# Whole fp32 probabilities and values in eight first-phase attention pairs of an attention plus two-MLP kernel

## The diff under test

Pairs 4 to 11 are worked as pairs 0 to 3 are: both heads' probabilities are kept whole in fp32 (one buffer of 2 x 576 columns), the pooled values are kept whole, with 64 columns of zeros between the two heads, and four fp32 products put both heads' results in the two halves of one bank, which one ScalarE copy takes to the staging buffer. The steps lo0, lo1, add0 and add1 go, and so do the three GpSimd operations that made the values' low parts. The four sums of x move from GpSimd to VectorE. The loads of a pair's keys, queries and values are issued at the steps scores, sub and norm of the pair before, and GpSimd pools the next pair's keys at exp and no longer at norm. `FIRST_TURNS` has a new table.

```diff
-    (2, 2, 3, 5, 5, 6, 6, 9, 10, 11, 11, 12, 13),
-    (9, 10, 11, 12, 12, 15, 15, 17, 17, 19, 19, 20, 21),
-    (17, 18, 19, 20, 20, 22, 22, 24, 25, 26, 26, 27, 27),
-    (25, 26, 27, 27, 27, 30, 30, 31, 32, 33, 33, 36, 36),
-    (67, 68, 68, 68, 70, 71, 71, 72, 73, 75, 75, 76, 77),
-    (75, 76, 76, 77, 78, 80, 80, 82, 82, 83, 83, 84, 84),
-    (83, 84, 85, 86, 86, 87, 87, 88, 88, 91, 91, 93, 94),
-    (91, 92, 94, 94, 94, 96, 96, 98, 98, 99, 99, 100, 101),
+FIRST_NAMES = ("scores", "sub", "exp", "sum", "norm", "turn0", "turn1", "values")
+    (2, 2, 3, 4, 5, 7, 11, 16),
+    (11, 11, 11, 11, 14, 17, 19, 21),
+    (19, 19, 20, 21, 22, 24, 25, 27),
+    (28, 28, 30, 30, 30, 34, 36, 37),
+    (64, 66, 67, 68, 69, 71, 72, 76),
+    (73, 73, 75, 77, 78, 80, 83, 87),
+    (83, 84, 85, 86, 87, 91, 92, 93),
+    (94, 94, 95, 96, 96, 98, 99, 100),
...
-        steady_first = dict(even, vp=vp[0:SP, :], pT_hi=pT_hi[0:SP, :], pT_lo=pT_lo[0:SP, :])
+        steady_first = dict(even_first, vp=vp_first[0:SP, :])
...
+        def x_done(t, e=1):
+            return t - PAIRS + 1 if t < FIRST_PAIRS else FIRST_PAIRS - PAIRS + 2 * (t - FIRST_PAIRS) + e + 1
...
-                if turn == ("exp" if t + 1 < FIRST_PAIRS else "turn0"):
+                if t + 1 < FIRST_PAIRS:
+                    if turn == "scores":
+                        load_k(t + 1)
+                    elif turn == "sub":
+                        load_q(t + 1)
+                    elif turn == "norm":
+                        load_v(t + 1)
+                elif turn == "turn0":
                     load_k(t + 1), load_q(t + 1)
-                elif turn == ("values0" if t + 1 < FIRST_PAIRS else "fetch"):
+                elif turn == "fetch":
                     load_v(t + 1)
...
-                if t < PAIRS:
+                if t < FIRST_PAIRS:
                     pooled = buf["vp"].rearrange("p (x d) -> p x d", d=D)[:, 0:3:2, :]
                     nc.gpsimd.tensor_tensor(pooled, v3[:, :, 0, :], v3[:, :, 1, :], ALU.add).then_inc(v_used, 1)
                     return
...
-            for op in XCOMBOS:
-                first_xsum(op)
...
+                    elif t >= FIRST_PAIRS:
+                        pe.wait_ge(x_summed, x_done(t, 0))
                     elif t >= PAIRS:
-                        pe.wait_ge(x_summed, 2 * (t - PAIRS) + 1)
+                        pe.wait_ge(phi_ready, 2 * t + 1)
...
-                    dst = buf["pT"][:, e * S:(e + 1) * S] if t < PAIRS else buf["pT_hi"]
+                    dst = buf["pT"][:, e * S:(e + 1) * S] if t < FIRST_PAIRS else buf["pT_hi"]
...
                 elif turn == "values":
                     act.wait_ge(pv_done, values_done(t, 1))
+                    if t >= PAIRS:
+                        if t >= PAIRS + 2:
+                            act.wait_ge(x_stored, (t - PAIRS - 1) * DMA)
+                        nc.scalar.activation(halves(x_stage(t)), acc(bank, HB), ACT.Copy).then_inc(x_summed, 1)
+                        return
...
             def x_slot(ph, op):
                 xlo(ph, op)
-                if ph == 0:
-                    return
-                if op == 0:
+                if op == (0 if ph else 3):
                     xsum(ph, 1)
                     xsum(ph, 4)
                 elif op == 1:
```

More of the change, by code:

```diff
@@ L229, in schedule @@
         for slots in pairs:
-            for slot, name in zip(slots, TURN_NAMES):
+            for slot, name in zip(slots, FIRST_NAMES if s < 0 else TURN_NAMES):
                 table.setdefault((s, slot), []).append((name, t))
@@ L316, in build @@
         kp = sb("kp", [P, 2 * SP])
+        vp_at = nc.sbuf_base
         vp = sb("vp", [P, 4 * D], F32R)
@@ L342, in build @@
         spare = [over(f"x_stage{n}", xc_lo_at, SPARE_AT + n * S, [S]) for n in range(2)]
+        vp_first = over("vp_first", vp_at, 0, [3 * D])
         probs_odd = over("probs_odd", xc_hi_at, SPARE_AT, [GROUPS * SP])
-        vp_other = over("vp_other", xc_hi_at, SPARE_AT + GROUPS * SP, [4 * D], F32R)
+        vp_other = over("vp_other", xc_hi_at, SPARE_AT + GROUPS * SP, [3 * D])
         def x_stage(t):
@@ L406, in build @@
                        (t_ps, a_ps[1], b_ps, a_ps[1]), (t_ps, t_ps, a_ps[0], t_ps))
-        steady_first = dict(even, vp=vp[0:SP, :], pT_hi=pT_hi[0:SP, :], pT_lo=pT_lo[0:SP, :])
+        steady_first = dict(even_first, vp=vp_first[0:SP, :])
         steady_odd = dict(steady_first, probs=probs_odd[:, :], vp=vp_other[0:SP, :])
-        steady = dict(steady_first, k_stage=v_stage[:, 0:S])
+        steady = dict(even, k_stage=v_stage[:, 0:S], vp=vp[0:SP, :], pT_hi=pT_hi[0:SP, :], pT_lo=pT_lo[0:SP, :])
         def buffers(t):
@@ L452, in build @@
         v_used = sem("v_used")
+        v_zeroed = sem("v_zeroed")
         f_sum = sem("f_sum")
@@ L511, in values_done @@
         def values_done(t, e):
-            return t + 1 if t < PAIRS else PAIRS + 2 * (t - PAIRS) + e + 1
+            return t + 1 if t < FIRST_PAIRS else FIRST_PAIRS + 2 * (t - FIRST_PAIRS) + e + 1
+        def x_done(t, e=1):
+            return t - PAIRS + 1 if t < FIRST_PAIRS else FIRST_PAIRS - PAIRS + 2 * (t - FIRST_PAIRS) + e + 1
         def plain_split(q, n):
@@ L563, in build @@
         down_banks = ((a_ps[1], b_ps, a_ps[0], t_ps), (b_ps, a_ps[0], a_ps[1], t_ps))
-        def x_operands(ph, op):
-            x, y, z, w = [quad(x_of(ph), HALVES[ph // 2], i) for i in range(4)]
-            return {1: (y, x, x), 4: (w, y, y), 2: (w, x, x), 6: (z, x, x)}[op]
         block = ctx.enter_context(nc.Block())
@@ L653, in store_x @@
             def store_x(t):
-                sp.wait_ge(x_summed, 2 * (t - PAIRS) + 2)
+                sp.wait_ge(x_summed, x_done(t))
                 sp.dma_start(xa_dram[:, t % PAIRS, t // PAIRS * S:(t // PAIRS + 1) * S], x_stage(t)
@@ L658, in attention @@
             def attention(turn, t):
-                if turn == "add1":
+                if turn == ("values" if t < FIRST_PAIRS else "add1"):
                     store_x(t)
@@ L738, in pool_values @@
                 v3 = buf["v_stage"].rearrange("p (e o d) -> p e o d", e=2, o=POOL)
-                done = 2 * min(t, PAIRS) + 4 * max(0, t - PAIRS)
+                done = 2 * min(t, FIRST_PAIRS) + 4 * max(0, t - FIRST_PAIRS)
                 halve(v3[:, :, 0:4, :], v3[:, :, 4:8, :], v_partial, done + 1)
@@ L745, in pool_values @@
                     pool.wait_ge(pv_done, values_done(before(t), 1))
-                if t < PAIRS:
+                if PAIRS <= t < PAIRS + 2:
+                    pool.wait_ge(v_zeroed, 2)
+                if t < FIRST_PAIRS:
                     pooled = buf["vp"].rearrange("p (x d) -> p x d", d=D)[:, 0:3:2, :]
@@ L760, in attention @@
                     pool_values(t)
-                elif turn == ("norm" if t + 1 < FIRST_PAIRS else "turn0") and t + 1 < JOBS:
+                elif turn == ("exp" if t + 1 < FIRST_PAIRS else "turn0") and t + 1 < JOBS:
                     pool_keys(t + 1)
@@ L768, in _ @@
                     pool_values(n)
[L769 to L777, removed]
+            for buf in (steady_first, steady_odd):
+                nc.gpsimd.memset(buf["vp"][:, D:2 * D], 0.0).then_inc(v_zeroed, 1)
             pool_keys(PAIRS)
@@ L799, in attention @@
                     elif t > PAIRS:
-                        pe.wait_ge(x_summed, (t - PAIRS) * 2)
+                        pe.wait_ge(x_summed, x_done(t - 1))
                     elif t == 3:
@@ L838, in attention @@
                         pe.wait_ge(v_used, t + 1)
-                    pe.wait_ge(plo_ready, 2 * (t - PAIRS) + e + 1)
+                    pe.wait_ge(plo_ready, 2 * (t - FIRST_PAIRS) + e + 1)
                     for n in range(2):
@@ L890, in plain_down @@
                     if k == 3:
-                        pe.wait_ge(x_summed, 2 * sum(FIRST_UP[:layer + 1]))
+                        pe.wait_ge(x_summed, sum(FIRST_UP[:layer + 1]))
                     else:
@@ L1038, in attention @@
                     act.wait_ge(pv_done, values_done(t, e))
-                    if e == 0 and t > PAIRS + 1:
-                        act.wait_ge(x_stored, (t - PAIRS - (t < FIRST_PAIRS)) * DMA)
+                    if e == 0:
+                        act.wait_ge(x_stored, (t - PAIRS) * DMA)
                     nc.scalar.activation(halves(x_stage(t)[mine]), acc(bank, HB)[other], ACT.Copy).then_inc(x_part, 1)
@@ L1360, in attention @@
                     mine = slice(e * D, (e + 1) * D)
-                    dve.wait_ge(x_part, 2 * (t - PAIRS) + e + 1)
+                    dve.wait_ge(x_part, 2 * (t - FIRST_PAIRS) + e + 1)
                     nc.vector.tensor_tensor(halves(x_stage(t)[mine]), acc(bank_t, HB)[mine], halves(x_stage(t)[mine]),
                                             ALU.add).then_inc(x_summed, 1)
-                elif turn == "values":
+                elif turn == "values" and t < PAIRS:
                     ops = slice(t // 2 * 2, t // 2 * 2 + 2)
@@ L1489, in xsum @@
             def xsum(ph, op):
```

(4 more changed lines are left out.)

## What the kernel has to compute

```python
# q, k, v: batch 8, heads 8, seq 576, head_dim 64
k_p = k.reshape(B, H, Sp, 8, D).mean(axis=3)      # Sp = 72
v_p = v.reshape(B, H, Sp, 8, D).mean(axis=3)
scores = scale * np.matmul(q, k_p.transpose(0, 1, 3, 2))
attn = softmax(scores)                            # sum + 1e-9
x = np.matmul(attn, v_p)                          # -> (4608, 512)
h = np.maximum(x @ w_in, 0.0)                     # 512 -> 2048
x = (s * h * h + b) @ w_out                       # 2048 -> 512
h = x @ w_in2
out = (h * sigmoid(h)) @ w_out2
```

## Baseline

| | before |
|---|---|
| median of 3 runs | 1610.84 us (1605.7 to 1612.11) |
| profiled execution, its own time | 1607.96 us |
| profiled execution, span | 1606.2 us |
| TensorE busy (PE) | 1570.3 us, 98% |
| VectorE busy (DVE) | 1029.9 us, 64% |
| ScalarE busy (ACT) | 857.3 us, 53% |
| GpSimd busy (POOL) | 266.4 us, 17% |
| granted TensorE clock, mean | 0.994 |
| first-phase slots, in the trace | about 39 to 302 us |

### One profiled run, no edit

The page is one execution under the profiler, slowest core; times in us unless marked ns, Lnnn a source line. Parts: engine busy times, 40 slices in busy tenths (PEclk is TensorE's granted clock), DMA queues, the critical chain, the costliest instruction groups (busy, mean ns, idle before and its releaser), DMA issues.

```text
span 1606.2 us, 19982 instructions
## 1 busy us (share of the span) xinstructions
PE 1570.3 (98%) x7890; PEld 1338.5 (83%) x7890; DVE 1029.9 (64%) x976; ACT 857.3 (53%) x892; POOL 266.4 (17%) x285
## 2 busy tenths in 40 slices
PE   8989989899999999999999999999999999999999
PEld 7889989788888888888888888888888888888887
DVE  5878788746774588457855784377537833664364
ACT  4575576466445644575455544664445446544442
POOL 4331142312311122011402330002010000000000
PEclk9999999999999999999999999999999999999999
DMA  6878989766566567566556676555555765555554
GB/s 190 320 270 341 357 316 346 288 230 215 186 210 214 194 221 283 204 209 207 203 203 205 216 251 250 200 196 202 195 204 177 252 240 195 192 190 195 193 189 167
DMA packets 106843, 365.96 MB, mean 228 GB/s; under 512 B 11264, under 2 KB 17408, under 8 KB 104704
## 3 DMA queue, kind: packets, MB, share of 16 engines
q1 hardware_dynamic: 101440, 355.51, 63.0%
q10 hardware_dynamic: 5312, 9.18, 1.6%
HBM read 288.23 MB, written 76.41 MB: 227 GB/s over the span
## 4 chain that ended last, share of the span: by engine, by line
PE 87%; DVE 5%; ACT 3%; issue 1%; POOL 1%; DMA 1%; SPq 0%; ACTq 0%; POOLq 0%; DVEq 0%
PE a_ps L969 21%; PE a_ps L947 21%; PE b_ps L947 16%; PE b_ps L969 15%; PE a_ps L876 2%; PE t_ps L843 2%; PE a_ps L898 2%; PE t_ps L811 2%; PE t_ps L832 1%; DVE w_sum L1390 1%; PE b_ps L876 1%; POOL v_stage L719 1%; PE t_ps L898 1%; DMA v_stage<-vP 1%; PE b_ps L898 1%
## 5 line engine op out<-in xcount | busy, mean ns | idle before, releaser
L1473 DVE TENSOR_TENSOR sp_lo<-gq,sp_hi 128x2016 fp32r<-128x2016 f32 (+1 forms) x104 | 188.8, 1828 | 142.6 <-ACT sp_hi L1156 142.4
L947 PE MATMUL a_ps<-xc_hi,ring 128*128 128x504 f32 x1024 | 275.3, 391 | 0.0
L969 PE MATMUL a_ps<-sp_hi,ring 128*128 128x504 f32 x1024 | 274.5, 390 | 0.0
L719 POOL TENSOR_TENSOR v_stage<-v_stage 72x128 f32<-72x128 f32 (+4 forms) x128 | 139.0, 1086 | 791.4 <-DMA v_stage<-vP 459.9
L947 PEld LDWEIGHTS a_ps<-xc_hi,ring 128*128 128x128 f32 x1024 | 193.0, 188 | 39.6
L969 PEld LDWEIGHTS a_ps<-sp_hi,ring 128*128 128x128 f32 x1024 | 192.3, 188 | 40.1
L1156 ACT ACTIVATE sp_hi<-gq 128x2016 fp32r<-128x2016 f32 (+1 forms) x104 | 153.9, 1495 | 106.0 <-PE b_ps L969 57.7
L947 PE MATMUL b_ps<-xc_hi,ring 128*128 128x504 f32 x768 | 206.1, 390 | 0.0
L969 PE MATMUL b_ps<-sp_hi,ring 128*128 128x504 f32 x768 | 205.7, 389 | 0.0
L947 PE MATMUL a_ps<-xc_lo,ring 128*128 128x504 f32 x512 | 178.8, 395 | 0.0
L969 PE MATMUL a_ps<-sp_lo,ring 128*128 128x504 f32 x512 | 169.9, 394 | 0.0
(11 more groups left out here) (195 smaller groups left out, 2322.3 us busy)
## 6 DMA issues: line engine op xcount, KB each, us to landing
ring<-w_dram SPq DMA_DIRECT2D x448, 512.0 KB, 3.2
w_dram<-w_stage SPq DMA_DIRECT2D x32, 1024.0 KB, 5.5
w_dram<-ring SPq DMA_DIRECT2D x48, 512.0 KB, 5.4
w_raw<-weights SPq DMA_DIRECT2D x16, 1024.0 KB, 5.9
v_stage<-vP SPq DMA_DIRECT2D x30, 288.0 KB
q_sb<-qT SPq DMA_DIRECT2D x29, 288.0 KB, 4.1
out<-yb ACTq DMA_DIRECT2D x15, 504.0 KB, 5.5
gq<-xa_dram SPq DMA_DIRECT2D x3, 2016.0 KB, 10.4
```

The source lines that it names most:

```text
L719: nc.gpsimd.tensor_tensor(left, left, right, ALU.add).then_inc(partial, 1)
L947: last = nc.tensor.matmul(bank[:, half, 0:th], ring[:, place_of(n), at:at + P], xc_of((xc_hi, xc_lo, xc_hi)[way], th)[:, j, k, :], start=( ...
L969: last = nc.tensor.matmul(bank[:, m, 0:th], ring[:, place_of(n), at:at + P], split_of((sp_hi, sp_lo, sp_hi)[way], th, turn, 2 * c + half), ...
L1473: nc.vector.tensor_tensor(dst, src, hi, ALU.subtract).then_inc(dlo_ready, 1)
```

## Timing with the edit

The kernel now needs 1.3% less time.

| | before | after |
|---|---|---|
| median | 1608.27 us (4 runs, 1603.02 to 1612.11) | 1587.51 us (4 runs, 1585.87 to 1589.46) |
| ratio | | 0.9874, 95% interval 0.9839 to 0.9908 |
| span of the profiled execution | 1606.2 us | 1587.7 us |
| first product of the first phase to first product of the next | 38.75 to 303.45 us: 264.7 us | 39.09 to 285.93 us: 246.8 us |

The kernel is 1.26% faster, some 20 us. The two profiled executions differ by 18.5 us in span, and 17.9 us of that lie between the first product of slot 0 and the first product of the next phase. Their slots begin 0.3 us apart, so nothing ahead of the slots explains the gain.

A forecast was written before the change was run, and what follows sets the result against it. It took a chain of waits passing between TensorE, ScalarE and VectorE to bound the first 300 us. 13 us of lost time gone less 5.5 us of added TensorE work gave 7.5 us gained: 1603.5 us, range 1595 to 1612.

The forecast's parts named there:

- VectorE is relieved of 19 us, and part of the waits goes with it: First phase: VectorE loses 24 us of steps, gains 4.8 us for sums of x; part of TensorE's waits goes too.
- TensorE pays 5.5 us: Eight pairs' fp32 products: 1.94 us a pair against 1.5 split; at least 3.6, up to 7 us more, 5.5 taken.
- 22 us are lost ahead of 302 us beyond products and attention work, and 13 of them go: TensorE ahead of 302 us: estimated 22 us lost beyond products and attention work, 13 us of it expected to go.
- The rest stays, since ScalarE's copies, exponentials and table changes between them remain on the chain: First phase: lost time beyond the 13 us stays, because this ScalarE work remains on the chain of waits.
- The way to the other side: First phase: TensorE's 7 us simply added, waits only renamed, sums hold up VectorE; about 1619 us; slower by over 0.5%: 0.08.

The follow-up runs named there:

- the method alone: Whole fp32 probabilities and values with both heads in one bank, put into the kernel before with old slots, loads, pooling order and GpSimd sums: 1599.38 us, ratio 0.9951.

## Looking back

### Why the prediction was right in its direction and wrong in its size

It forecast 1603.5 us with a range of 1595 to 1612; the measured median is 1587.5 us, with a ratio of 0.9874 (0.9839 to 0.9908), about 20 us gained where 7.5 were forecast.

**The main cause of the gain.** TensorE's waits between 30 and 330 us fell from 23.4 to 6.3 us, and it took two things together. With whole fp32 probabilities and values alone, on the old slots, the kernel took 0.9951 of the time before (1599.4 against 1607.4 us): the low parts and additions no longer stand between transposes, products and the next use of the bank (the PSUM bank that the pair's two heads share). With the new slots put under it (and the loads and the sums of x moved) it is 0.9874; with all but the new slots it is 0.9942. So the new slots are worth about 11 us by the ratios (0.9874 / 0.9942 = 0.993). That size is loose: the two intervals together leave some 4 to 17 us (an estimate), and the single traces give 5.5 us (the shortest of nine runs with all but the new slots) and 10.6 us (the longest of four with the method alone). Under the old method the new slots, with its eight later steps placed between them in the one way that was tried, made the kernel 0.35% slower (1.0035): slots 0 to 31 won 5.5 us, slots 32 to 63 and 96 to 127 lost 6.3 and 4.6, and TensorE waited 17.2 us for low parts and additions instead of 8.0.

**Where it was won.** Slots 0 to 31 went from 77.8 to 64.9 us, 66.7 with the method alone; slots 64 to 95 went from 73.6 to 65.1 us, but 75.1 with the method alone and 73.3 with all but the new slots. In the old slots, with the method alone, TensorE there waited 7.5 us for normalized probabilities and for a bank that the scores borrow from the MLP products; no removal of low parts could end that. The new slots do two things that no run separates: they move the steps in time, and, since the slot also decides which bank the scores use, only four of the eight pairs borrow one where seven did before.

**"VectorE is relieved of 19 us, and part of the waits goes with it": half right.** VectorE's busy time fell by 20.7 us over the span (1029.9 to 1009.2). But its load was not the limit. With 32 more subtractions of 747 ns on it that nobody waits for, it was busier from 30 to 300 us than before the change (229.25 against 222.06 us), and the kernel took 0.9896 of the time before; it was still 1.04% faster. The place of the removed steps in the order counted, as the prediction also said. This holds for slots 0 to 95; in the last stage VectorE is nearly full, in the kernel after 19.58 of the 20 us from 260 to 280 us.

**"TensorE pays 5.5 us": too small, but not the failure.** A head's four split products take 0.53 us of TensorE when it does not wait, 1.06 us for a pair; the fp32 ones take 1.94 us. Eight pairs pay 8 x 0.88 = 7.0 us, the top of what the prediction allowed.

By the Trainium skill, page "FP8 and Floating Point Precision", section "TensorE Precision Notes", true fp32 takes four passes through the array. The trace agrees roughly: each of the four fp32 products of 288 columns stands in it as two records of 243 ns, 485 ns in all, where a split one takes some 132 ns, so the ratio is 3.7.

**"22 us are lost ahead of 302 us beyond products and attention work, and 13 of them go": the step that failed, the term of lost time.** The loss is what the stretch takes beyond TensorE's own work. The 128 products take 1.58 us each, 202 us. A pair took 1.13 us of scores, 2 x 0.50 of transposes and 2 x 0.53 of products, 3.2 us, so eight pairs took 25.5 us, and the scores of pair 12 at the end 1.5 us: 229 us of 264.7, a loss of 36 us. The prediction gives no working for its 22 us. Its prices for a pair's steps come from pieces of the chain of waits behind which TensorE had stood still, 0.74 us for transposes that take 0.50 back to back and 0.75 for products that take 0.53; who prices a pair so takes for work what is loss. Of the 36 us, 23.5 are TensorE's idle time, close to the 22; the other 12 are records that took longer than back to back, some 5 us of them by the lower clock. After the change the same sum is 202 + 8 x 4.07 + 1.2 = 236 of 246.8 us, a loss of 11, of which 6.2 are idle time. So 25 us of loss went, where 13 were forecast, and 7 were paid, where 5.5 were: 18, which is what the two traces differ by in this stretch. (Transposes and scores cost 0.55 and 1.23 us where they stand in an unbroken chain; with these the losses are 34 and 9 us, and the difference is the same.)

**Why more of it went than expected.** First, the prediction has no term for the new slots, and they are a quarter to a half of the gain. Second, a wait here costs more than its length: the scores of pair 6 waited 3.1 us for keys that GpSimd pooled behind the values' low parts, and then TensorE ran at 1.2 GHz, its ten records taking 2.74 us and not 1.39. Before, the clock was 0.86, 0.97 and 0.91 in the three stretches of 20 us from 60 to 120 us; by those rows 0.26 x 20 = 5 us of clock were lost at most, and after the change it is 1.00 in all three. Nor is it the one execution: the mean granted clock was 0.9993 in the changed kernel (4 runs), 0.9968 with all but the new slots (9 runs), 0.9965 with the method alone (4 runs) and 0.9961 in the kernel before (18 runs; 0.9956 in 7 others). By these means some 5 of the 20 us are clock (an estimate, 0.0032 x 1600), nearly all of it by the new slots.

The Trainium skill, page "TensorE: Matmul & The Clock Gate", section "HAM oscillation — how this bites in real kernels", describes the same chain, a wait for data that lowers the clock for the work behind it; the trace agrees.

**"The rest stays, since ScalarE's copies, exponentials and table changes between them remain on the chain": failed too.** The work is still done, but it left the chain. Between 30 and 340 us ScalarE's pieces of the chain fell from 38.1 to 11.5 us. Both kernels make ten table changes of 1.28 us; eight of them stood on the chain before, 9.6 us, all in slots 64 to 95, and one after, 0.99 us. With the method alone it was four, with all but the new slots five, and with the new slots under the old method four; so it takes both to clear them. In slots 64 to 95 the normalized probabilities, which come behind the exponential and its table, are then nearly always ready when TensorE comes to them.

**What remains** is the last stage, 62.1 us, which is 1.9 us longer than before. There TensorE waits 3.2 us for split weights, and the clock is 0.91 from 260 to 280 us. The chain to this wait is a load of raw weights, 8.8 us up to 258.1 us, and then 14 us, most of them VectorE's, three of the four sums of x (1.2 us each) among them. With the sums back on GpSimd this wait was 1.6 us, but one of 3.5 us for pair 12's scores came in its place.

**The way to the other side** (the waits change only their names, TensorE pays 7 us, the sums of x hold up VectorE, 1619 us) did not come, but two parts of it are seen: slots 64 to 95 with the method on the old slots took 75.1 us against 73.6, and the sums of x do stand on the chain of the last stage. Its figure does not add up either: 7 us on the 1610.84 us of before are 1617.8 us.

**What stays open.** How much the earlier loads and the sums of x on VectorE add on the new slots. With the loads put back the kernel took 0.9910, with the sums put back 0.9900, and both intervals overlap that of the full change (0.9839 to 0.9908). On the old slots the two together brought nothing measurable. Which of the new slots matter most, and whether by time or by bank, was not tried.

### To carry to other kernels

When work is laid between the products of a full TensorE, compute the loss of a stretch as its length less the work at back-to-back prices (from one start to the next in the timeline), not from pieces of the chain of waits; here that is 36 us against an estimate of 22. Ask also of each thing on the chain whether the new order leaves it there: the table changes cost the same after the change, and all but one were off the chain. Fewer steps between TensorE's turns are worth more than the engine time they free, and they pay in full only when the steps that are left are placed anew. Where an engine off the path delivers late, look at what stands ahead of the late item in its queue.

### What the runs showed of the hardware

- A wait of 3.1 us on TensorE was followed by half clock: 2.74 us for ten records that take 1.39, and the same again after a wait of 3.48 us (2.74 us) with the sums of x put back on GpSimd and with the method alone. A wait of 3.19 us after the change came with 0.91 in its stretch of 20 us too. Waits of 2.62 us ahead of five transposes were followed by full clock in the kernel before (0.74 us) and by half clock with all but the new slots (1.28 us); a wait of 1.52 us was followed by half clock (1.26 us) with the new slots under the old method.
- fp32 products of 72x288, eight records, took 1.94 us in every pair looked at. They are four products for both heads, where four split ones for one head took 0.53 us, so 3.7 times for each product and 1.8 times for a pair.
- A group on GpSimd varies a lot: two halvings of the same 128x288 keys took 3.76 us in one pair and 1.31 in another of the same execution. The cause was not looked into.
- A table change of ScalarE took 1.28 us each time, ten times between 20 and 330 us in both kernels.
